# One attention visit moved from block 4 to block 5, and one weight split moved ahead of another, in a fused recurrence and two MLPs

## The chip, the cores and the metric

The kernel runs on one core of one Trainium2 chip. The metric is the time on the device in microseconds (us), the median of three runs. A core has a matrix engine (TensorE, in rows PE, its weight loads PEld), a vector engine (VectorE, DVE), an engine for activations and copies (ScalarE, ACT), a general one (GpSimd, POOL), and SyncE (SP), which here only issues transfers. Each works through its own list of instructions in order, and they wait for each other on semaphores.

## What is computed

A gated linear recurrence over 768 steps (4 batches, 8 heads of 48 columns) is followed by two MLPs over its 3072 output rows of 384 columns, all in float32:

```python
f = 1.0 / (1.0 + np.exp(-f_logit))
for t in range(S):
    state = f[:, :, t, :, None] * state + np.einsum('bhd,bhe->bhde', k[:, :, t], v[:, :, t])
    y[:, :, t] = np.einsum('bhd,bhde->bhe', q[:, :, t], state)
...
gate = 1.0 / (1.0 + np.exp(-(x @ w_gate)))          # first MLP, d_ff 1536
x = gate * (x @ w_val) @ w_out
...
h = x @ w_in                                        # second MLP, d_ff 2048
out = h * (1.0 / (1.0 + np.exp(-1.702 * h))) @ w_out
```

## The kernel before

**Products.** Every matrix product of the MLPs is made as three: each operand is split into a rounded part (`_hi`) and the rest (`_lo`), and `products` (L1323 to L1325) multiplies hi by hi, lo by hi and hi by lo. A weight piece is split in two steps: a cast that writes `w_hi` (on ScalarE in `w1_first_part`, L772; the first pieces on GpSimd), and a subtraction on VectorE that writes `w_lo` (`first_w1_second_part`, L1075, for the thirds of pieces 0 and 1; `w1_second_part`, L1085, for the whole pieces from 2 on).

**Blocks.** The first MLP runs in blocks of 128 columns of d_ff, 12 to a group of rows; the first group, g = 0, has 256 rows, so its 12 blocks are q = 0 to 11, and each of them uses a weight piece for the first time. In block q TensorE does `hidden` (the gate product, 9 matmuls, then the value product, 9 matmuls), then perhaps a *visit*, then `out` of block q-1 (9 matmuls). ScalarE does the sigmoid of the gate (L889), then, when VectorE has multiplied it by the value (L1138), the cast to `act_hi` (L897); VectorE subtracts for `act_lo` (L1157). TensorE's gate product of block q waits for the sigmoid of block q-1 (`sig_done`), because both use the same accumulator bank; its value product waits for the multiplication of block q-1 in the same way. Its `out` waits for `act_lo`.

**Visits.** The recurrence is worked off in units between the products of the first MLP. A visit (`visit`) is TensorE's share of a unit: a transposition of keys, scores, outputs of the unit before and its sums. Around it ScalarE turns `f` into the gate (`forget`, L798), copies the transposed keys (`take_k`, L810) and copies a unit's outputs (`take_y`, four copies, L826); VectorE runs two scans ahead of the visit (`begin_decay`, L1002, and `end_decay`, L1013), masks scores (L1035), updates and decays the state (L1044, L1027), and adds the second half of the outputs (`add_y`, L1052); GpSimd scales keys and queries (L697, L683). A visit waits until the visit before it has had its outputs added (`wait_y` in `visit`). The table VISIT_AT says in which blocks visits stand, PREPARE_AT where the scans stand and FORGET_AT where `forget` stands.

**Weights.** ScalarE also issues the load of each weight piece into a buffer of four slots: `load_w1(t)` waits until the piece that had its slot is split. In block 0 it issues pieces 4 and 5, in block q piece q+5. The wait of piece 5 is that all of piece 1 is split, the last third of it included:

```python
def wait_w1(eng, t):
    if t > 1:
        eng.wait_ge(w1_split, t - 1)
    else:
        wait_first_w1(eng, t, W_PARTS - 1)
...
if t >= 4:
    wait_w1(act, t - 4)
act.dma_start(w1_staged(t), w1[:, t * PIECE1:(t + 1) * PIECE1]).then_inc(w1_loaded[t % 4], 16)
```

ScalarE's order in a block of the first group is: sigmoid, cast to `act_hi`, `take_k`, `take_y` and `forget` where the block has them, the cast of piece q+3 to `w_hi`, the load of piece q+5, and then the sigmoid of the next block.

Of the kernel before, what the change touches and what calls it, by code (L numbers as in the profile page):

```python
# [16 lines left out]
def gla_moe_moe2(nc, q_t, k_t, f_t, v_n, v_t, w1, w2, out_t, x_dram, x2_dram):  # L17
# [38 lines left out]
    VISITS = [(None, n, (), None) for n in range(UG)] + [(None, None, (), n) for n in range(UG)]  # L56
# [7 lines left out]
    VISIT_AT = {}  # L64
    first = BEFORE_MLP
    for g in range(NG1 - 1):
        for j in (0, 1, 3, 4, 6, 8) if g == 0 else (0, 1, 3, 4, 5, 7, 8, 9):
            VISIT_AT[g, j] = first
            first += 1
    assert first == len(VISITS)  # L70
# [14 lines left out]
    with ExitStack() as ctx:  # L85
# [9 lines left out]
        def wait(eng, s, value):  # L95

            if value > 0:
                eng.wait_ge(s, value)
# [314 lines left out]
        def hidden_ps(b, h):  # L413

            return att_ps[:, 0, :] if h else up_ps[:, b.j % 2, :]
# [76 lines left out]
        with nc.Block() as block:  # L492
# [263 lines left out]
            def _(act):  # L756
# [127 lines left out]
                for q, b in enumerate(BLOCK):  # L884
                    if b.first_mlp:
                        act.wait_ge(gate_ready, q + 1)
                    wait(act, act_split, q - 1)
                    if b.first_mlp:
                        act.activation(act_f[:, b.t, 0:b.n], up_ps[:, 0, 0:b.n], ACT.Sigmoid).then_inc(sig_done, 1)  # L889
                    else:  # L890
                        for h, at in enumerate(parts_of(b)):
                            act.wait_ge(hid_ready, q - BLOCKS1 + h + 1)
                            act.activation(act_f[:, b.t, at], hidden_ps(b, h)[:, at], ACT.Sigmoid, scale=1.702).then_inc(sig_done, 1)  # L893
                    wait(act, act_used, q - 1)
                    for h, at in enumerate(parts_of(b)):
                        act.wait_ge(mul_done, q + h + 1)
                        act.copy(act_hi[:, b.t, at], act_f[:, b.t, at]).then_inc(act_hi_done, 1)  # L897
                    turned = made = None
                    if b.first_mlp and (b.g, b.j) in VISIT_AT:
                        turned, _, _, made = VISITS[VISIT_AT[b.g, b.j]]  # L900
                    if turned is not None:
                        take_k(turned)
                    if q == 0:
                        for n in range(UG):
                            take_state(n)
                    if b.q == 3:

                        take_y(made)
                    if b.first_mlp and (b.g, b.j) in FORGET_AT:
                        forget(FORGET_AT[b.g, b.j])  # L910
                    if made is not None and b.q != 3:
                        take_y(made)
                    if made is not None:
                        if b.g:
                            load_v(made + 4)
                    if q == 0:
                        load_w1(4)
                    if b.first_mlp and b.g == 0:
                        if b.j + AHEAD < J1:
                            w1_first_part(b.j + AHEAD)  # L920
                        if b.j + 5 < J1:
                            load_w1(b.j + 5)
                    if b.first_mlp and b.g < NG1 - 1 and b.j == SPLIT_AT1:
                        x_first_part(b.group + 1)
                    if b.group >= NG1 - 1 and b.group < NG1 + NB - 1 and b.j == SPLIT_AT2:
                        x_first_part(b.group + 1)
                    if b.group == NG1 - 1:
                        for t in range(J2):
                            if w2_free_at[t] + 1 == b.j:
                                w2_first_part(t)  # L930
                    if b.group == NG1 and b.j == 0:
                        for t in range(J2):
                            if w2_free_at[t] + 1 > J1 - 1:
                                w2_first_part(t)
# [46 lines left out]
            def _(dve):  # L981
# [40 lines left out]
                def decay_state(n):  # L1022

                    u = Unit(n)
                    wait_state(dve, n - UG)
                    dve.wait_ge(after_done, n + 1)
                    dve.tensor_tensor(state[:, u.p, :, :], state[:, u.p, :, :],  # L1027
                                      chunks(after_of(n))[:, :, 1].unsqueeze(2).to_broadcast([P, CH, D]),
                                      ALU.mult).then_inc(state_decayed, 1)
# [41 lines left out]
                def first_w1_second_part(t, m):  # L1071

                    piece, at = part_of(t, m), slice(m * PART, (m + 1) * PART)
                    dve.wait_ge(first_w1_hi_done, t * W_PARTS + m + 1)
                    dve.tensor_tensor(w_lo[:, piece], w1_staged(t)[:, at], w_hi[:, piece].bitcast(F32),  # L1075
                                      ALU.subtract).then_inc(first_w1_split, 1)

                def w1_second_part(t):

                    piece = slice(t * PIECE1, (t + 1) * PIECE1)  # L1080
                    if t < AHEAD:
                        dve.wait_ge(first_w1_hi_done, 2 * W_PARTS + 1)
                    else:
                        dve.wait_ge(w1_hi_done, t - AHEAD + 1)
                    dve.tensor_tensor(w_lo[:, piece], w1_staged(t), w_hi[:, piece].bitcast(F32),  # L1085
                                      ALU.subtract).then_inc(w1_split, 1)
# [47 lines left out]
                for q, b in enumerate(BLOCK):  # L1134
                    if b.first_mlp:
                        dve.wait_ge(sig_done, q + 1)
                        dve.wait_ge(value_ready, q + 1)
                        dve.tensor_tensor(act_f[:, b.t, 0:b.n], act_f[:, b.t, 0:b.n], up_ps[:, 1, 0:b.n],  # L1138
                                          ALU.mult).then_inc(mul_done, 1)
                    else:  # L1140
                        for h, at in enumerate(parts_of(b)):
                            dve.wait_ge(sig_done, q + h + 1)
                            dve.tensor_tensor(act_f[:, b.t, at], act_f[:, b.t, at], hidden_ps(b, h)[:, at], ALU.mult).then_inc(mul_done, 1)  # L1143
                    if b.q == 0:
                        first_w1_second_part(1, 1)
                        first_w1_second_part(0, 2)

                    v = VISIT_AT.get((b.g, b.j)) if b.first_mlp else None
                    ahead = PREPARE_AT.get((b.g, b.j), UNITS) if b.first_mlp else UNITS
                    if ahead < UNITS:  # L1150
                        begin_decay(ahead)
                    if v is not None:
                        after_visit(v)

                    for h, at in enumerate(parts_of(b)):
                        dve.wait_ge(act_hi_done, q + h + 1)
                        dve.tensor_tensor(act_lo[:, b.t, at], act_f[:, b.t, at], act_hi[:, b.t, at].bitcast(F32),  # L1157
                                          ALU.subtract).then_inc(act_split, 1)
                    if b.j == 0 and b.group:
                        take_out(b.group - 1)  # L1160

                    if b.q == 3:

                        add_y(VISITS[v][3], v)
                    if 0 < b.q < J1 and b.j + 2 < J1:
                        w1_second_part(b.j + 2)
                    if b.q == 0:
                        decay_state(UG)
                        first_w1_second_part(1, 2)
                    if ahead < UNITS:  # L1170
                        end_decay(ahead)
                        decay_state(ahead)
                    if b.q == 0:
                        w1_second_part(b.j + 2)
                    if v is not None and VISITS[v][3] is not None and b.q != 3:
                        add_y(VISITS[v][3], v)
                    if b.first_mlp and b.g < NG1 - 1 and b.j == SPLIT_AT1:
                        x_second_part(b.group + 1)
                    if b.group >= NG1 - 1 and b.group < NG1 + NB - 1 and b.j == SPLIT_AT2:
                        x_second_part(b.group + 1)  # L1180
                    if b.group == NG1 and b.j == SPLIT_AT2:
                        least_of_rows()
                    if b.group == NG1 and b.j == SPLIT_AT2 + 4:
                        flag()
# [291 lines left out]
```

## Time and profile before

| | us |
|---|---|
| median of 3 runs (lowest, highest) | 929.75 (929.75, 929.99) |
| the profiled execution | 929.93 |
| its span, first to last instruction | 928.2 |
| TensorE busy in the span | 919.3 |

The profiled execution lies 0.18 us above the median, and 1.7 us of it lie outside the span. The mean granted clock of TensorE was 0.998 of full speed. Busy time is not efficiency: it says only that TensorE had a matmul in hand. Where it had none, a row shows in square brackets how long it was idle and who released it.

### The profile page before, as it was taken

To read this page: it belongs to the slowest core of one execution; us is meant where nothing else is said; L and a number is where in the kernel's file an instruction comes from. 1 tells how busy PE (TensorE), PEld (TensorE's weight loads), DVE (VectorE), ACT (ScalarE), POOL (GpSimd) and SP (SyncE) were. 2 spreads that over 40 slices of the span, in tenths; PEclk is the share of its full clock that TensorE was granted. 3 is DMA by queue.
4 is the path that set the end of the run, shared out by engine and by line. 5 is a ranking of instruction groups with operands and counts; after the bars stand their busy time and mean duration, and the time that the engine had idled before them with its cause. 6 is when DMAs were issued, how large, how long until landed. Compare 5 with 4: busy or idle time off the path is not lost.

```text
span 928.2 us, 17950 instructions
## 1 busy us (share of the span) xinstructions
PE 919.3 (99%) x7183; PEld 774.4 (83%) x7183; DVE 432.9 (47%) x796; ACT 327.9 (35%) x711; POOL 137.3 (15%) x182
## 2 busy tenths in 40 slices
PE   9999999999999999999999999999999999999997
PEld 7899988888888888888888888888888888888886
DVE  7987664465437445543422243443443443433433
ACT  3654433332334333232334432332332332332232
POOL 6322221122102211211024400000000000000000
PEclk9999999999999999999999999999999999999999
DMA  9844332213212321310143220100200200200001
GB/s 198 232 116 98 85 73 61 48 31 84 58 45 54 74 48 41 80 42 10 58 117 91 79 69 1 36 33 1 68 1 1 68 1 0 68 1 1 35 0 37
DMA packets 109079, 52.15 MB, mean 56 GB/s; under 512 B 96064, under 2 KB 101056, under 8 KB 108992
## 3 DMA queue, kind: packets, MB, share of 16 engines
q1 hardware_dynamic: 95392, 41.35, 17.7%
q10 hardware_dynamic: 13600, 9.61, 4.1%
q8 instruction: 59, 0.97, 0.5%
q14 instruction: 28, 0.23, 0.1%
HBM read 37.16 MB, written 9.44 MB: 50 GB/s over the span
## 4 chain that ended last, share of the span: by engine, by line
PE 96%; DVE 1%; issue 1%; ACT 1%; POOL 0%; ACTq 0%; DVEq 0%; POOLq 0%
PE all_ps L1323 30%; PE all_ps L1325 29%; PE all_ps L1324 29%; PE all_ps L1286 2%; PE all_ps L1297 1%; PE all_ps L1306 1%; PE all_ps L1250 1%; PE all_ps L1316 1%; PE all_ps L1239 1%; PE all_ps L1235 0%; PE all_ps L1359 0%; DVE w_lo L1075 0%; DVE after_prod L1002 0%; ACT w_hi L772 0%; DVE w_lo L1085 0%
## 5 line engine op out<-in xcount | busy, mean ns | idle before, releaser
L1323 PE MATMUL all_ps<-x_hi,w_hi 128*128 128x512 f32 (+1 forms) x795 | 294.3, 370 | 1.3 <-DVE w_lo L1085 0.6
L1325 PE MATMUL all_ps<-x_hi,w_lo 128*128 128x512 f32 (+1 forms) x795 | 293.4, 369 | 0.0
L1324 PE MATMUL all_ps<-x_lo,w_hi 128*128 128x512 f32 (+1 forms) x795 | 293.4, 369 | 0.0
L1323 PE MATMUL all_ps<-act_hi,w_hi 128*128 128x512 f32 (+1 forms) x543 | 208.2, 383 | 0.0
L1325 PE MATMUL all_ps<-act_hi,w_lo 128*128 128x512 f32 (+1 forms) x543 | 203.4, 375 | 0.0
L1324 PE MATMUL all_ps<-act_lo,w_hi 128*128 128x512 f32 (+1 forms) x543 | 203.1, 374 | 0.0
L897 ACT CAST act_hi<-act_f 128x512 fp32r<-128x512 f32 (+1 forms) x181 | 106.9, 591 | 244.0 <-DVE act_f L1138 166.9
L1323 PEld LDWEIGHTS all_ps<-x_hi,w_hi 128*128 128x128 f32 x795 | 149.8, 188 | 27.3 <-issue 0.8
L1325 PEld LDWEIGHTS all_ps<-x_hi,w_lo 128*128 128x128 f32 x795 | 149.8, 188 | 25.2
L1324 PEld LDWEIGHTS all_ps<-x_lo,w_hi 128*128 128x128 f32 x795 | 149.8, 188 | 25.1
L1157 DVE TENSOR_TENSOR act_lo<-act_f,act_hi 128x512 fp32r<-128x512 f32 (+1 forms) x181 | 118.4, 654 | 83.7 <-ACT act_hi L897 83.5
L1138 DVE TENSOR_TENSOR act_f<-act_f,all_ps 128x512 f32<-128x512 f32 (+1 forms) x84 | 51.2, 610 | 203.7 <-PE all_ps L1325 203.4
L1143 DVE TENSOR_TENSOR act_f<-act_f,all_ps 128x512 f32<-128x512 f32 (+1 forms) x97 | 66.1, 682 | 167.5 <-ACT act_f L893 167.4
L893 ACT ACTIVATE act_f<-all_ps 128x512 f32<-128x512 f32 (+1 forms) x97 | 57.5, 593 | 187.3 <-PE all_ps L1325 187.3
L1323 PEld LDWEIGHTS all_ps<-act_hi,w_hi 128*128 128x128 f32 x543 | 102.0, 188 | 19.7
L1325 PEld LDWEIGHTS all_ps<-act_hi,w_lo 128*128 128x128 f32 x543 | 102.1, 188 | 18.6
L1324 PEld LDWEIGHTS all_ps<-act_lo,w_hi 128*128 128x128 f32 x543 | 102.2, 188 | 17.2
L889 ACT ACTIVATE act_f<-all_ps 128x512 f32<-128x512 f32 (+1 forms) x84 | 45.0, 536 | 131.0 <-PE all_ps L1325 130.8
L697 POOL TENSOR_TENSOR k_dec<-k_raw,after_prod 128x256 f32<-128x256 f32 x44 | 39.6, 899 | 275.5 <-issue 273.4
L826 ACT COPY y_t<-all_ps 48x128 f32<-48x128 f32 x176 | 45.7, 260 | 15.7 <-DVE state L1044 13.5
L715 POOL TENSOR_TENSOR w_lo<-stage,w_hi 128x768 fp32r<-128x768 f32 x16 | 29.2, 1839 | 83.4 <-ACT w_hi L779 83.4
L1013 DVE TENSOR_TENSOR_SCAN to_prod<-gate,starts 128x264 f32<-128x264 f32 x44 | 40.2, 913 | 0.0
(96 smaller groups left out, 529.2 us busy)
## 6 DMA issues: line engine op xcount, KB each, us to landing
stage<-w SPq DMA_DIRECT2D x16, 384.0 KB, 3.2
x_dram<-final SPq DMA_DIRECT2D x36, 128.0 KB, 2.6
x_raw<-x_dram SPq DMA_DIRECT2D x6, 768.0 KB, 4.9
out_t<-final SPq DMA_DIRECT2D x17, 256.0 KB, 2.2
f_raw<-f_t SPq DMA_DIRECT2D x90, 48.0 KB, 2.1
k_raw<-k_t SPq DMA_DIRECT2D x88, 48.0 KB, 2.2
q_raw<-q_t SPq DMA_DIRECT2D x88, 48.0 KB
stage<-w ACTq DMA_DIRECT2D x6, 576.0 KB, 4.3
```

The source lines that it names most:

```text
L697: pool.tensor_tensor(by_chunk(k_dec[:, n % 4, :]), k, chunks(after_of(n))[:, :, 2:], ALU.mult).then_inc(k_dec_done, 1)
L826: last = act.copy(y[rows[i], :, r, :], banks(v)[rows[r], i, STATE_COL:STATE_COL + BLOCKS * C].rearrange("p (c t) -> p c t", c=BLOCKS))
L889: act.activation(act_f[:, b.t, 0:b.n], up_ps[:, 0, 0:b.n], ACT.Sigmoid).then_inc(sig_done, 1)
L893: act.activation(act_f[:, b.t, at], hidden_ps(b, h)[:, at], ACT.Sigmoid, scale=1.702).then_inc(sig_done, 1)
L897: act.copy(act_hi[:, b.t, at], act_f[:, b.t, at]).then_inc(act_hi_done, 1)
L1013: dve.tensor_tensor_scan(to_of(n), gate_of(n), starts[:, u.s, :], 1.0, ALU.mult, ALU.max).then_inc(scan_done, 1)
L1138: dve.tensor_tensor(act_f[:, b.t, 0:b.n], act_f[:, b.t, 0:b.n], up_ps[:, 1, 0:b.n], ALU.mult).then_inc(mul_done, 1)
L1143: dve.tensor_tensor(act_f[:, b.t, at], act_f[:, b.t, at], hidden_ps(b, h)[:, at], ALU.mult).then_inc(mul_done, 1)
L1157: dve.tensor_tensor(act_lo[:, b.t, at], act_f[:, b.t, at], act_hi[:, b.t, at].bitcast(F32), ALU.subtract).then_inc(act_split, 1)
L1323: pe.matmul(dst, w_hi[:, at:at + P], m_hi, start=first, stop=False)
L1324: pe.matmul(dst, w_hi[:, at:at + P], m_lo, start=False, stop=False)
L1325: return pe.matmul(dst, w_lo[:, at:at + P], m_hi, start=False, stop=last)
```

## The change

In the first group the fourth visit stands in block 5 in place of block 4; the others stay. The two special orders that held for block 3 (ScalarE copies the outputs before `forget`, VectorE adds them before it splits weights) now hold for block 5 and no longer for block 3. And in block 0 VectorE splits the whole third piece (index 2) first, then the last third of the second piece (index 1), and decays the state last; before, it was state, last third, third piece.

```diff
-        for j in (0, 1, 3, 4, 6, 8) if g == 0 else (0, 1, 3, 4, 5, 7, 8, 9):
+        for j in (0, 1, 3, 5, 6, 8) if g == 0 else (0, 1, 3, 4, 5, 7, 8, 9):
...
-                    if b.q == 3:
+                    if b.q == 5:
...
                         take_y(made)
...
-                    if made is not None and b.q != 3:
+                    if made is not None and b.q != 5:
                         take_y(made)
...
                     if b.q == 0:
+
+                        w1_second_part(b.j + 2)
+                        first_w1_second_part(1, 2)
                         decay_state(UG)
-                        first_w1_second_part(1, 2)
                     if ahead < UNITS:
                         end_decay(ahead)
                         decay_state(ahead)
-                    if b.q == 0:
-                        w1_second_part(b.j + 2)
```

VectorE's list around the end of block 0. The 128x384 row is a third of piece 1, the 128x1152 row the whole piece 2, and L1157 is `act_lo` of block 0. Before:

```order
L1157 TENSOR_TENSOR act_lo<-act_f,act_hi 128x256
L1027 TENSOR_TENSOR state<-state,after_prod 128x192
L1075 TENSOR_TENSOR w_lo<-stage,w_hi 128x384
L1085 TENSOR_TENSOR w_lo<-stage,w_hi 128x1152
L1138 TENSOR_TENSOR act_f<-act_f,all_ps 128x256
```

And now:

```order
L1157 TENSOR_TENSOR act_lo<-act_f,act_hi 128x256
L1085 TENSOR_TENSOR w_lo<-stage,w_hi 128x1152
L1075 TENSOR_TENSOR w_lo<-stage,w_hi 128x384
L1027 TENSOR_TENSOR state<-state,after_prod 128x192
L1138 TENSOR_TENSOR act_f<-act_f,all_ps 128x256
```

The whole piece moved to the front, and the last third of piece 1 now stands behind it.

ScalarE's list from block 3's `act_hi` (first row) to block 5, the difference:

```order
 L897 CAST act_hi<-act_f 128x256
 L810 COPY k_rows<-all_ps 128x224
-L826 COPY y_t<-all_ps 48x2x64 x4
-L798 ACTIVATE gate<-f_raw 128x4x64
+L798 ACTIVATE gate<-f_raw 128x4x64
+L826 COPY y_t<-all_ps 48x2x64 x4
 L772 CAST w_hi<-stage 128x1152
 L765 DMA stage<-w 128x1152
 L889 ACTIVATE act_f<-all_ps 128x256
 L897 CAST act_hi<-act_f 128x256
-L810 COPY k_rows<-all_ps 128x224
-L826 COPY y_t<-all_ps 48x2x64 x4
```

In block 3 the same instructions stand ahead of the sigmoid of block 4 (L889), in another order. In block 4 the copies of the visit are gone; they stand in block 5 now.

## Rows read from the trace of the kernel before

**Rows 1.** The page: busy time, share of the span, instructions.

```profile
PE 919.3 (99%) x7183; PEld 774.4 (83%) x7183; DVE 432.9 (47%) x796; ACT 327.9 (35%) x711; POOL 137.3 (15%) x182
```

**Rows 2.** Waits of TensorE, 15 to 60 us: total, times, longest.

```profile
PE all_ps L1286 <- issue: 0.6, 1, 0.6
PE all_ps L1323 <- DVE w_lo L1085: 0.6, 1, 0.6
PE all_ps L1323 <- ACT act_f L889: 0.5, 1, 0.5
```

**Rows 3.** Timeline of TensorE: start, duration (us), line, [idle before <- releaser].

```profile
23.50 0.28 PE L1325 MATMUL all_ps<-x_hi,w_lo 128*128 128x256 f32 x1
...
27.29 0.39 PE L1323 MATMUL all_ps<-x_hi,w_hi 128*128 128x256 f32 x1 [0.57 <-DVE w_lo L1085]
...
32.98 0.35 PE L1250 MATMUL all_ps<-ident,k_dec 112*128 112x112 f32 x2
...
34.27 0.38 PE L1323 MATMUL all_ps<-act_hi,w_hi 128*128 128x256 f32 x1
...
35.45 0.28 PE L1323 MATMUL all_ps<-x_hi,w_hi 128*128 128x256 f32 x1
...
37.61 0.36 PE L1250 MATMUL all_ps<-ident,k_dec 112*128 112x112 f32 x2
38.54 0.44 PE L1286 MATMUL all_ps<-scores,v_raw 64*48 64x64 f32 x16 [0.57 <-issue]
...
40.72 0.28 PE L1323 MATMUL all_ps<-x_hi,w_hi 128*128 128x256 f32 x1
...
44.60 0.36 PE L1323 MATMUL all_ps<-x_hi,w_hi 128*128 128x256 f32 x1 [0.48 <-ACT act_f L889]
```

**Rows 4.** Timeline of VectorE, blocks 0 to 4.

```profile
25.15 0.35 DVE L1027 TENSOR_TENSOR state<-state,after_prod 128x192 f32<-128x192 f32 x1
25.42 0.55 DVE L1075 TENSOR_TENSOR w_lo<-stage,w_hi 128x384 fp32r<-128x384 f32 x1
25.89 1.34 DVE L1085 TENSOR_TENSOR w_lo<-stage,w_hi 128x1152 fp32r<-128x1152 f32 x1
27.16 0.41 DVE L1138 TENSOR_TENSOR act_f<-act_f,all_ps 128x256 f32<-128x256 f32 x1
...
31.34 0.41 DVE L1138 TENSOR_TENSOR act_f<-act_f,all_ps 128x256 f32<-128x256 f32 x1
31.68 0.89 DVE L1002 TENSOR_TENSOR_SCAN after_prod<-gate,starts 128x264 f32<-128x264 f32 x1
...
33.01 1.84 DVE L1085 TENSOR_TENSOR w_lo<-stage,w_hi 128x1152 fp32r<-128x1152 f32 x1
...
35.64 0.41 DVE L1138 TENSOR_TENSOR act_f<-act_f,all_ps 128x256 f32<-128x256 f32 x1
...
37.91 0.42 DVE L1052 TENSOR_TENSOR y_t<-y_t,all_ps 128x256 f32<-128x256 f32 x1 [0.92 <-ACT y_t L826]
...
39.81 0.42 DVE L1138 TENSOR_TENSOR act_f<-act_f,all_ps 128x256 f32<-128x256 f32 x1 [0.21 <-ACT act_f L889]
40.15 0.70 DVE L1002 TENSOR_TENSOR_SCAN after_prod<-gate,starts 128x264 f32<-128x264 f32 x1
```

**Rows 5.** Timeline of ScalarE; ACTq is its sequencer's transfer issue.

```profile
26.00 0.37 ACTq L765 DMA_DIRECT2D stage<-w  x1
26.41 0.39 ACT L889 ACTIVATE act_f<-all_ps 128x256 f32<-128x256 f32 x1
...
36.13 0.41 ACT L897 CAST act_hi<-act_f 128x256 fp32r<-128x256 f32 x1 [2.48 <-DVE act_f L1138]
...
39.39 0.38 ACT L889 ACTIVATE act_f<-all_ps 128x256 f32<-128x256 f32 x1
...
44.08 0.38 ACT L889 ACTIVATE act_f<-all_ps 128x256 f32<-128x256 f32 x1
```

**Rows 6.** Timeline of GpSimd, the key scaling of unit 6.

```profile
32.70 0.93 POOL L697 TENSOR_TENSOR k_dec<-k_raw,after_prod 128x256 f32<-128x256 f32 x1 [0.69 <-issue]
```

More of the change, by code:

```diff
@@ L1160, in _ @@
                         take_out(b.group - 1)
-                    if b.q == 3:
+                    if b.q == 5:
                         add_y(VISITS[v][3], v)
@@ L1172, in _ @@
                         decay_state(ahead)
-                    if b.q == 0:
-                        w1_second_part(b.j + 2)
-                    if v is not None and VISITS[v][3] is not None and b.q != 3:
+                    if v is not None and VISITS[v][3] is not None and b.q != 5:
                         add_y(VISITS[v][3], v)
```

## The prediction

> **What bounds the kernel.** I read the page first: TensorE is busy for 919.3 of 928.2 us [rows 1]. All work of this change leaves TensorE's instructions the same in number and size, so it can only change how long TensorE stands idle, and only in the blocks that it touches. Next I read TensorE's waits between 15 and 60 us: three of half a microsecond each [rows 2]. The timeline puts them in place [rows 3]. At 27.29 the gate product of block 2 begins after 0.57 us idle, released by the split of the third piece. At 38.54 the visit of block 4 begins its output product after 0.57 us; what released it is the output addition of the visit before, which ended on VectorE at 37.91 + 0.42 = 38.33 [rows 4]. At 44.60 the gate product of block 6 begins after 0.48 us, held by the sigmoid of block 5, which ended at 44.08 + 0.38 = 44.46 [rows 5]. Together 1.62 us: that is the most that can be gained here, 0.17% of the time. What matters in this stretch is therefore not TensorE but the two lists behind it, VectorE's and ScalarE's.
>
> **Lengths that I use** [rows 3]: hidden of a block 37.61 - 35.45 = 2.16; a visit 34.27 - 32.98 = 1.29; `out` behind a visit 35.45 - 34.27 = 1.18; `out` straight behind hidden is 9 matmuls at 2.16 / 18 = 0.12, so 1.08. TensorE starts 44.60 - 44.46 = 0.14 after a sigmoid's end, VectorE's multiplication 39.81 - 39.77 = 0.04 after it [rows 4, 5].
>
> **First edit: block 0's splits.** Piece 2 is split at once behind `act_lo`, at 25.15 in place of 25.89 [rows 4]; with a pitch of 27.16 - 25.89 = 1.27 the next instruction starts at 26.42. Its wait at TensorE would fall to almost nothing. But the last third of piece 1 moves from 25.42 to 26.42, and so its end from 25.97 to 26.97. ScalarE's load of piece 5 waits for just that: it was issued at 26.00, 0.03 behind [rows 5], and the sigmoid of block 1, which stands behind the load in ScalarE's list, began at 26.41. Its product had been there since 23.50 + 0.28 = 23.78 [rows 3], so nothing but the list held it. I conclude that the load's wait holds the sigmoid: load at 27.00, sigmoid at 27.41 to 27.80. Then TensorE's gate product of block 2, which waits for this sigmoid, starts at 27.94, not 27.29: **+0.65**. The multiplication of block 1 starts at 27.84, not 27.16: +0.68. The Trainium skill, page "DMA: Bandwidth & Descriptors", section "Anatomy of one DMA — SWDGE (gpsimd) path", states that a transfer's semaphore wait is made by the issuing engine's sequencer before dispatch; it speaks against this edit in the same way as the row does, and without it the sum would be that of rival 1.
>
> VectorE had no gap from 27.16 to the multiplication of block 3 at 35.64 (no row of the stretch shows idle time ahead of it [rows 4]), so it carries the 0.68 through: multiplication of block 2 at 32.02, of block 3 at 36.32. TensorE's value product of block 3 waits for the former, so TensorE is 0.68 late too, and begins hidden of block 4 at 36.13. The later load of piece 5 costs nothing more: issued at 27.00, it is cast at 32.9.
>
> **Second edit: the visit leaves block 4.** From block 3's multiplication to block 4's sigmoid ScalarE's list takes 39.39 - 35.64 = 3.75 [rows 4, 5]; `forget` and the output copies only change places. So that sigmoid starts at 36.32 + 3.75 = 40.07 and ends at 40.45. TensorE ends hidden of block 4 at 38.29 and `out` at 39.37, and now has no visit to do (1.29 plus its wait of 0.57). It waits for the sigmoid until 40.59: **a new wait of 1.22**. The old one at the visit goes (-0.57), since the addition has a whole block's time. Block 5: 40.59 + 2.16 + 1.29 + 1.18 = 45.22 for the gate product of block 6, where the sigmoid of block 5 is long done (-0.48). Before it was 44.60: so far **+0.62**. By terms 0.65 + 1.22 - 0.57 - 0.48 = 0.82, and the 0.2 between is what the matmuls behind each of the removed waits cost extra, and rounding; I go by the starts.
>
> **What is late next.** Block 4 now has scans and no mask or state update between them, as block 2 had before. There the list from one multiplication to the next took 35.64 - 31.34 = 4.30, and a 128x1152 split in it took 1.84 in place of 1.34 while GpSimd scaled keys from 32.70 [rows 4, 6]; the scan at 31.68 took 0.89, while that of block 4 took 0.70 [rows 4], which I take: 4.30 - 0.19 = 4.11, and 3.61 without the collision. Here the alignment is the same (scaling starts 0.13 after the scan's end), so I take the collision. The Trainium skill, "SBUF — State Buffer", section "Who interferes with whom", has VectorE instructions with two inputs in SBUF lock out GpSimd instructions that read it, and the reverse; rule and row agree in kind, and by the rule the split would be held until the scaling's end, 33.63 - 33.01 = 0.62, for the 0.50 of the row.
>
> Multiplication of block 4 at 40.49, of block 5 at 40.49 + 4.11 = 44.60, sigmoid of block 6 at 44.60 + 3.75 = 48.35, done 48.73, before TensorE asks at 45.22 + 2.16 + 1.29 + 1.18 = 49.85. Multiplication of block 6 at 48.77; block 6 has scans and a visit, as block 4 had before, whose list took 44.08 - 39.81 = 4.27; sigmoid of block 7 at 53.04 to 53.42, TensorE 53.56. It asks at 49.85 + 2.16 + 1.08 = 53.09: **a wait of 0.47**, none without the collision. Before, the same product began at 44.60 + 7.87 = 52.47 or some 0.07 later. So the shift is then 53.56 - 52.5 = **+1.06**, between +0.6 and +1.2. Block 7 has neither scans nor visit, so ScalarE catches up with 2 us to spare, and from there on TensorE only carries the shift to the end. Against the profiled execution: 929.93 + 1.06 = 930.99; the median lies 0.18 lower, so **930.8 us**.
>
> **Rivals.** A measurement of this kernel tells a change from none from about 0.2% on, 1.9 us: under 927.9 or over 931.6.
>
> 1. *The load's wait doesn't hold the sigmoid.* For it: the sigmoid's own inputs are ready. Against it: 26.00 and 26.41 in a row. Then block 2 starts at 26.80 + 0.14 = 26.94, 0.35 early, but TensorE meets VectorE's unchanged multiplication of block 2 and is back on its old times. Sigmoid of block 4 ends at 39.77, TensorE 39.91 after the same wait of 1.22, block 6 at 44.54 (-0.06), and the late wait of 0.47 comes as above: +0.4, 930.15 us. Chance 0.15.
> 2. *All three waits go.* The sigmoid of block 4 would have to be ready by 39.37 or before, over a microsecond earlier than ScalarE's list gives it. -1.62: 928.1 us, still not told from no change. Chance 0.07.
> 3. *Measurably slower.* VectorE's list is TensorE's bound from block 1 to block 6, and each further collision with GpSimd adds 0.5 [rows 4, 6], the whole of which goes to the sigmoids. All GpSimd work here moves along with VectorE, so alignments mostly stay; but the scaling of unit 5 and the output additions of block 3 get new neighbours. It decides from two further collisions on: 1.06 + 1.0 = 2.06, 931.8 us. Chance 0.07.
> 4. *The waits merely change places*, and the sum is within 0.4 of nothing, because blocks 3 and 4 take less on ScalarE than their old lists say. 929.8 us. Chance 0.10.
>
> **How the numbers follow.** My forecast has 0.61, with its own range 930.2 to 931.3 (no collision and a shorter list, to one more collision). The range 929.4 to 931.5 takes in rivals 1 and 4 and leaves out 2 and 3. Faster by over 0.2% would need more than all idle time there is: 0.02. Slower: rival 3 and the upper edge of the forecast, 0.08. No change that can be told: 0.90.
>
> **What would show it.** The load row of ScalarE at about 27.0 and the sigmoid at 27.4 (rival 1: 26.0 and 26.4); TensorE's gate product of block 2 at 27.9, released by a sigmoid and not by a split; a wait of about 1.2 us at 40.6, released by a sigmoid; none at block 5's visit; a wait of 0 to 0.5 at 53.6, and in VectorE's rows a split of 1.8 us near 42. The prediction is wrong if these add up to something else than +0.6 to +1.5, or if TensorE's rows behind 60 us don't keep the shift; or if pauses of 1.2 us cost it granted clock, which no row here shows.

## The result, and the profile after

| | before | after |
|---|---|---|
| median (lowest, highest), 20 runs each | 929.95 (929.40, 931.40) | 931.50 (930.04, 932.89) |
| ratio, 95% interval | | 1.0014 (1.0008 to 1.0021) |
| the profiled execution, its span | 929.93, 928.2 | 930.04, 928.3 |

The changed kernel is slower, by 0.7 to 2.0 us (0.08 to 0.21%), most likely 1.3. Its profiled execution is the fastest of its 20 runs, and its span is only 0.1 us longer than that of before. So spans must not be compared as they stand: block 0's first product begins at 18.64 us in the trace of before and at 17.84 in that of after. The change has no part in this. The kernel's first matmuls (L1239, ahead of all other work of TensorE, and the same in every version) took 5.86 us in the trace of before and 4.80 in that of after. I therefore measure each trace from block 0's first product to the last matmul (the **stretch**): before 922.94 - 18.64 = 904.30, after 923.28 - 17.84 = 905.44, +1.14. Of this +1.07 has come by block 8's first product (33.89 us behind block 0's before, 34.96 after); from there to the last matmul it is 870.41 and 870.48 us, so behind block 8 TensorE only carries the shift, as forecast. The mean granted clock is 0.999 of full speed after, 0.998 before: the pauses of 1.2 us cost no clock.

Waits of TensorE between 15 and 60 us, after; total, times, longest. The three waits of [rows 2] are gone, and one releaser has taken their place (the second line is a wait in block 0, which the trace of before has too, of 0.21 us):

```profile
PE all_ps L1323 <- ACT act_f L889: 2.4, 3, 1.2
PE all_ps L1323 <- DVE x_lo L1068: 0.2, 1, 0.2
```

Timeline of TensorE, after: block 0's first product, the product of block 2, `out` of block 3, the product of block 5, the visit of block 5, and the products of blocks 6 and 8 (compare [rows 3]).

```profile
17.84 0.47 PE L1323 MATMUL all_ps<-x_hi,w_hi 128*128 128x256 f32 x1
...
27.29 0.36 PE L1323 MATMUL all_ps<-x_hi,w_hi 128*128 128x256 f32 x1 [1.20 <-ACT act_f L889]
...
37.65 0.28 PE L1323 MATMUL all_ps<-act_hi,w_hi 128*128 128x256 f32 x1
...
39.82 0.35 PE L1323 MATMUL all_ps<-x_hi,w_hi 128*128 128x256 f32 x1 [0.94 <-ACT act_f L889]
...
42.05 0.35 PE L1250 MATMUL all_ps<-ident,k_dec 112*128 112x112 f32 x2
...
44.51 0.28 PE L1323 MATMUL all_ps<-x_hi,w_hi 128*128 128x256 f32 x1
...
52.80 0.36 PE L1323 MATMUL all_ps<-x_hi,w_hi 128*128 128x256 f32 x1 [0.26 <-ACT act_f L889]
```

The split no longer releases block 2, a sigmoid does, after 1.20 us in place of 0.57. The visit and block 6 have no bracket: those two waits are gone. Blocks 5 and 8 have new ones. ScalarE's side of it, after:

```profile
26.38 0.33 ACTq L765 DMA_DIRECT2D stage<-w  x1
26.76 0.38 ACT L889 ACTIVATE act_f<-all_ps 128x256 f32<-128x256 f32 x1 [0.62 <-DVE w_lo L1075]
...
39.29 0.38 ACT L889 ACTIVATE act_f<-all_ps 128x256 f32<-128x256 f32 x1
...
52.27 0.38 ACT L889 ACTIVATE act_f<-all_ps 128x256 f32<-128x256 f32 x1
```

The sigmoid of block 1 stands idle for 0.62 us, and its releaser is the 128x384 split, on which it doesn't depend at all: it is the load ahead of it in the list, at 26.38, that waits for the split. VectorE, after, from the new order in block 0 on:

```profile
24.53 1.35 DVE L1085 TENSOR_TENSOR w_lo<-stage,w_hi 128x1152 fp32r<-128x1152 f32 x1
25.80 0.55 DVE L1075 TENSOR_TENSOR w_lo<-stage,w_hi 128x384 fp32r<-128x384 f32 x1
...
27.18 0.42 DVE L1138 TENSOR_TENSOR act_f<-act_f,all_ps 128x256 f32<-128x256 f32 x1 [0.56 <-ACT act_f L889]
...
35.67 0.41 DVE L1138 TENSOR_TENSOR act_f<-act_f,all_ps 128x256 f32<-128x256 f32 x1
...
41.19 1.85 DVE L1085 TENSOR_TENSOR w_lo<-stage,w_hi 128x1152 fp32r<-128x1152 f32 x1
...
43.83 0.41 DVE L1138 TENSOR_TENSOR act_f<-act_f,all_ps 128x256 f32<-128x256 f32 x1
```

The split ends at 25.80 + 0.55 = 26.35, the load goes at 26.38. At 41.19 stands the split of 1.85 us that block 4 was forecast to get from the collision with GpSimd, whose key scaling ran beside it:

```profile
40.88 0.95 POOL L697 TENSOR_TENSOR k_dec<-k_raw,after_prod 128x256 f32<-128x256 f32 x1 [4.56 <-issue]
```

### The profile page after: what moved, and what is told of

It is laid out like the page before. It is cut to its first block, busy times and chain, and to the rows that moved or that the text cites. A ratio compares the mean times of both kernels' runs of the same rounds, so it can differ in the third digit from the quotient of the medians.

```text
span 928.3 us, 17950 instructions
## 1 busy us (share of the span) xinstructions
PE 918.7 (99%) x7183; PEld 773.8 (83%) x7183; DVE 433.8 (47%) x796; ACT 327.9 (35%) x711; POOL 138.7 (15%) x182
## 4 chain that ended last, share of the span: by engine, by line
PE 94%; DVE 2%; issue 1%; ACT 1%; SPq 1%; DMA 0%; POOL 0%; ACTq 0%; DVEq 0%; POOLq 0%
PE all_ps L1323 30%; PE all_ps L1325 29%; PE all_ps L1324 29%; PE all_ps L1286 2%; PE all_ps L1297 1%; PE all_ps L1306 1%; PE all_ps L1250 1%; PE all_ps L1316 1%; DVE after_prod L1002 0%; DMA stage<-w 0%; SPq L574 0%; ACT w_hi L772 0%; DVE w_lo L1085 0%; DVE w_lo L1075 0%; DVE to_prod L1013 0%
## 5 line engine op out<-in xcount | busy, mean ns | idle before, releaser
L1157 DVE TENSOR_TENSOR act_lo<-act_f,act_hi 128x512 fp32r<-128x512 f32 (+1 forms) x181 | 118.5, 655 | 83.1 <-ACT act_hi L897 83.0
L889 ACT ACTIVATE act_f<-all_ps 128x512 f32<-128x512 f32 (+1 forms) x84 | 45.0, 536 | 131.8 <-PE all_ps L1325 130.9
```

## The experiments

Twelve kernels, with 11 runs of each in its median; the kernel before was run 33 times beside each of the three sets (1 to 4, 5 to 8, 9 to 12). "Stretch" is each trace's first product of block 0 to last matmul, against 904.30 of before, and "to block 8" the part of it up to block 8's first product, against 33.89.

| run | median (before beside it) | ratio, 95% interval | block 0 starts | last matmul | stretch | to block 8 |
|---|---|---|---|---|---|---|
| 1 changed kernel again | 931.35 (930.26) | 1.0011 (1.0002 to 1.0020) | 18.52 | 923.89 | +1.07 | +0.91 |
| 2 splits only | 930.49 (930.26) | 1.0005 (0.9996 to 1.0014) | 18.28 | 923.30 | +0.72 | +0.68 |
| 3 visit only | 930.64 (930.26) | 1.0003 (0.9994 to 1.0012) | 18.51 | 923.15 | +0.34 | +0.26 |
| 4 changed, load of piece 5 late | 930.38 (930.26) | 1.0001 (0.9992 to 1.0010) | 18.11 | 922.74 | +0.33 | +0.27 |
| 5 table entry only | 930.64 (930.38) | 1.0003 (0.9994 to 1.0012) | 18.26 | 923.79 | +1.23 | +1.15 |
| 6 visit only, keys scaled later | 930.88 (930.38) | 1.0005 (0.9996 to 1.0014) | 18.79 | 922.93 | -0.16 | -0.17 |
| 7 visit only, scans in block 3 | 930.00 (930.38) | 0.9996 (0.9987 to 1.0005) | 18.47 | 923.23 | +0.46 | +0.33 |
| 8 changed, load late, scans in block 3 | 930.25 (930.38) | 0.9999 (0.9990 to 1.0008) | 18.20 | 923.83 | +1.33 | +0.47 |
| 9 changed, f loaded first | 931.77 (930.17) | 1.0020 (1.0011 to 1.0029) | 18.96 | 924.27 | +1.01 | +0.92 |
| 10 before, f loaded first | 930.39 (930.17) | 1.0000 (0.9991 to 1.0009) | 17.92 | 923.25 | +1.03 | +1.00 |
| 11 as 7, f loaded first | 929.96 (930.17) | 1.0001 (0.9992 to 1.0010) | 18.04 | 922.08 | -0.26 | -0.34 |
| 12 as 8, f loaded first | 930.37 (930.17) | 1.0004 (0.9994 to 1.0013) | 18.86 | 922.41 | -0.75 | -0.86 |

The intervals of the times are nearly 1 us to either side; only runs 1 and 9 differ from before by more. What tells the others apart are their traces, one execution each. From block 8's first product to the last matmul all of them but run 8 took 870.42 to 870.57 us (before 870.41, after 870.48). So nothing behind block 8 depends on the version, and two stretches can differ by 0.16 us for no reason of theirs; the last column is free of that.

### Run 1: the changed kernel once more

> The changed kernel as it is, once more. Theory L (ScalarE's load of piece 5 holds the sigmoid of block 1, and the sigmoid of block 4 is no longer covered): over the kernel before by 0.9 to 1.5 us in the median, TensorE waits of about 1.2 us ahead of the gate product of block 2 and about 1.0 us ahead of that of block 5. Rival H (the longer median comes from the kernel's first 18 us, which begin the first block later or earlier from run to run): the two waits are there, but the time from the start of block 0 to the end differs between runs by far less than the totals do.

Measured: +1.0 us by the ratio, +1.07 in the stretch, waits of 1.19, 0.95 and 0.26. Both halves of the expectation hold: the theory's waits are there, and block 0 starts 0.68 us later than in the trace of after, which is most of the difference of their spans (929.3 and 928.3). The late start comes from the kernel's first matmuls once more: they took 5.74 us here and 4.80 in the trace of after.

### Run 2: only the order of the splits

```diff
                     if b.q == 0:
+                        w1_second_part(b.j + 2)
+                        first_w1_second_part(1, 2)
                         decay_state(UG)
-                        first_w1_second_part(1, 2)
...
-                    if b.q == 0:
-                        w1_second_part(b.j + 2)
```

> The kernel before with only the order of block 0's splits changed (piece 2, last third of piece 1, state), visits as before. Theory L: +0.7 us, all from the wait ahead of block 2 (1.2 us, released by a sigmoid), carried through by VectorE. Rival (the split order is free and the visit is the whole cost): 0, wait ahead of block 2 below 0.4 us.

Measured: +0.72 in the stretch. The waits of TensorE in its timeline:

```profile
27.56 0.35 PE L1322 MATMUL all_ps<-x_hi,w_hi 128*128 128x256 f32 x1 [1.20 <-ACT act_f L889]
...
38.85 0.44 PE L1285 MATMUL all_ps<-scores,v_raw 64*48 64x64 f32 x16 [0.57 <-issue]
...
44.91 0.35 PE L1322 MATMUL all_ps<-x_hi,w_hi 128*128 128x256 f32 x1 [0.48 <-ACT act_f L889]
```

The wait ahead of block 2 is that of after; the other two are those of [rows 2] to a hundredth. Block 2 begins 0.63 us later behind block 0 than before, and block 8 0.68: the delay made in block 0 is carried through. In this trace the rival that the order is free falls; the median alone (+0.23, interval from -0.4 to +1.3 us) couldn't have told.

### Run 3: only the visit, with its special order

```diff
-        for j in (0, 1, 3, 4, 6, 8) if g == 0 else (0, 1, 3, 4, 5, 7, 8, 9):
+        for j in (0, 1, 3, 5, 6, 8) if g == 0 else (0, 1, 3, 4, 5, 7, 8, 9):
...
-                    if b.q == 3:
+                    if b.q == 5:
...
-                    if made is not None and b.q != 3:
+                    if made is not None and b.q != 5:
```

> The kernel before with only the fourth visit moved to block 5, together with the special order of block 3 moved to block 5. Theory L: +0.4 us: the waits at the visit (0.57) and ahead of block 6 (0.48) go, waits of about 1.2 us ahead of block 5 and of up to 0.5 us ahead of block 8 come. Rival (the visit is the whole cost): +1.1 to +1.5 us. With the run above it also tells whether the two costs add up to that of the changed kernel.

Measured: +0.34 in the stretch, and the waits

```profile
27.18 0.39 PE L1323 MATMUL all_ps<-x_hi,w_hi 128*128 128x256 f32 x1 [0.58 <-DVE w_lo L1085]
...
39.69 0.36 PE L1323 MATMUL all_ps<-x_hi,w_hi 128*128 128x256 f32 x1 [0.94 <-ACT act_f L889]
...
52.66 0.36 PE L1323 MATMUL all_ps<-x_hi,w_hi 128*128 128x256 f32 x1 [0.27 <-ACT act_f L889]
```

Block 2 waits as before, blocks 5 and 8 as after. The two edits add up: up to block 8 0.68 + 0.26 = 0.94, and both together gave 0.91 in run 1 and 1.07 in the trace of after. (The whole stretches give 0.72 + 0.34 = 1.06 against 1.07; that this agrees to a hundredth is luck, since behind block 8 they differ by more than that.)

### Run 4: the load of piece 5 behind the sigmoid

```diff
+                    if q == 1:
+                        load_w1(5)
                     wait(act, act_used, q - 1)
...
-                        if b.j + 5 < J1:
+                        if 0 < b.j and b.j + 5 < J1:
                             load_w1(b.j + 5)
```

> The changed kernel with ScalarE's load of piece 5 issued behind the sigmoid of block 1 in place of ahead of it. Theory L: the wait ahead of block 2 falls from 1.2 to 0.1 to 0.3 us and the sigmoid of block 1 begins as soon as the cast ahead of it is over; the time falls by 0.6 us against the changed kernel, to +0.4 us over before. Rival (the sigmoid is held by something else, its product or the vector engine): no change, the wait stays at 1.2 us.

Measured: +0.33 in the stretch, 0.74 less than run 1. ScalarE's timeline:

```profile
24.69 0.42 ACT L798 ACTIVATE gate<-f_raw 128x256 f32<-128x256 f32 x1 [1.34 <-DMA f_raw<-f_t]
24.69 0.40 ACTq L765 DMA_DIRECT2D stage<-w  x1
25.13 1.16 ACT L772 CAST w_hi<-final 128x1152 fp32r<-128x1152 f32 x1
26.20 0.38 ACT L889 ACTIVATE act_f<-all_ps 128x256 f32<-128x256 f32 x1
26.47 0.34 ACTq L765 DMA_DIRECT2D stage<-w  x1
```

The sigmoid starts when the cast ahead of it is over, and now ahead of the load. That shows the mechanism: the same two splits in the same order cost nothing (+0.33, with the visit alone +0.34) once the sigmoid no longer stands behind the load's wait. The wait ahead of block 2 was still 0.53, not 0.1 to 0.3: here the f of unit 5 landed late, held `forget` for 1.34 us and thereby the cast and the sigmoid. This is a second thing that can hold the same sigmoid, and it led to runs 9 to 12. With the same late load and f in time, run 12 has the wait that was expected here, 0.18 us:

```profile
27.13 0.35 PE L1325 MATMUL all_ps<-x_hi,w_hi 128*128 128x256 f32 x1 [0.18 <-ACT act_f L889]
```

### Run 5: the table entry alone

```diff
-        for j in (0, 1, 3, 4, 6, 8) if g == 0 else (0, 1, 3, 4, 5, 7, 8, 9):
+        for j in (0, 1, 3, 5, 6, 8) if g == 0 else (0, 1, 3, 4, 5, 7, 8, 9):
```

> Only the table entry changed (fourth visit in block 5); the special order stays with block 3 and block 0's splits stay as before. Theory L: the special order matters little, since in block 3 it only exchanges two things on ScalarE: from the first product of block 0 to that of block 8 +0.2 to +0.4 us over before, as with the visit and the special order moved together. Rival: without the special order in block 5 the output addition comes later and the visit of block 6 waits for it by 0.3 us or more: +0.6 us.

Measured: +1.23 in the stretch and +1.15 to block 8, a miss, but not by the rival: the visit of block 6 had no wait. The f of unit 5 landed later still,

```profile
25.76 0.42 ACT L798 ACTIVATE gate<-f_raw 128x256 f32<-128x256 f32 x1 [2.15 <-DMA f_raw<-f_t]
```

and TensorE waited 1.30 us ahead of block 2. From block 2's first product (27.76) to block 8's (53.30) it took 25.54 us, run 3 took 52.66 - 27.18 = 25.48. So the special order is worth nothing to TensorE that these traces show, though block 2 was late in one of them for another reason. To ScalarE in block 3 it is worth 0.13 us: from block 3's multiplication to the next sigmoid it took 3.76 with the old order here and 3.63 with the new one in run 3.

### Run 6: no collision in block 4

```diff
                 def decay(n):
+                    if n == 7:
+                        pool.wait_ge(scan_done, n + 1)
```

> The visit-only kernel in which GpSimd scales unit 7's keys only after VectorE's second scan, so that it doesn't run beside the split of piece 6 in block 4. Theory C (the collision makes the late wait ahead of block 8): that split falls from 1.85 to 1.35 us, the multiplication of block 5 comes 0.5 us earlier and the wait of 0.27 us ahead of block 8 goes: 0.25 us less than the visit-only kernel. Rival (the wait ahead of block 8 is ScalarE's own list, whatever GpSimd does): it stays.

VectorE's multiplications of blocks 4 and 5 and the split between them:

```profile
39.85 0.42 DVE L1140 TENSOR_TENSOR act_f<-act_f,all_ps 128x256 f32<-128x256 f32 x1 [1.09 <-ACT act_f L891]
...
41.33 1.35 DVE L1087 TENSOR_TENSOR w_lo<-stage,w_hi 128x1152 fp32r<-128x1152 f32 x1
...
43.46 0.42 DVE L1140 TENSOR_TENSOR act_f<-act_f,all_ps 128x256 f32<-128x256 f32 x1
```

43.46 - 39.85 = 3.61 (the prediction's number without the collision), against 43.83 - 39.71 = 4.12 after (its number with it: 4.11). The wait of 0.27 ahead of block 8 went, as expected, and the stretch was 0.50 shorter than in run 3, where 0.25 was expected; the wait ahead of block 5, which this edit doesn't touch, was 0.11 shorter too. The median was not: +0.5 us by the ratio, with an interval that holds a gain as well as a loss.

### Runs 7 and 8: the scans of unit 6 in block 3

```diff
-            PREPARE_AT.update({(g, j): n + 5 for n, j in enumerate((1, 2, 4, 6, 8, 10))})
+            PREPARE_AT.update({(g, j): n + 5 for n, j in enumerate((1, 3, 4, 6, 8, 10))})
```

Run 7 is run 3 with this, run 8 is run 4 with this.

> The visit-only kernel with the scans of unit 6 moved from block 2 to block 3, which the later visit allows. Theory D (VectorE's list in blocks 1 to 3 sets when the sigmoid of block 4 comes): VectorE's list in block 2 gets 2 us shorter, the wait ahead of block 5 goes from 0.94 us to about 0, and the time from the first product of block 0 to that of block 8 falls by 1.0 us below that of the kernel before: 929.0 us. Rival (the work only changes its block, and the sum of VectorE's work up to block 5 decides): as the visit-only kernel, +0.3 us over before.

> The whole changed kernel with the load of piece 5 behind the sigmoid of block 1 and the scans of unit 6 in block 3. Theory D with L: as the run above or up to 0.3 us better (the third piece split first is then worth something, since nothing waits behind it): 1.0 to 1.3 us below before. Rival: VectorE's order in block 0 gives nothing, equal to the run above.

Both missed: forecast were 1.0 to 1.3 us less than before, measured +0.33 and +0.47 to block 8, and medians 0.38 and 0.13 us under before, with intervals that hold no change as well. In both, f was late again (at 25.76 and 25.41 with 2.06 and 1.93 us idle), and the gain was given away in blocks 2 and 3. The load of piece 4 stands behind `forget` in ScalarE's list, so in run 7 it was issued late too, at 25.77, and the cast of that piece waited for it for 1.47 us; that is the wait ahead of block 3. Run 7's waits of TensorE:

```profile
27.90 0.36 PE L1323 MATMUL all_ps<-x_hi,w_hi 128*128 128x256 f32 x1 [1.34 <-ACT act_f L889]
...
32.26 0.36 PE L1323 MATMUL all_ps<-x_hi,w_hi 128*128 128x256 f32 x1 [0.89 <-ACT act_f L889]
```

There is no wait left from there on: block 3's first product to block 8's took 52.69 - 32.26 = 20.43 us, before 52.53 - 30.63 = 21.90. Run 7 alone doesn't prove theory D by this, since TensorE came to block 5 late and so needed no wait. Run 12 settles it: there block 3 begins 11.98 us behind block 0 (before 11.99), VectorE's list from the multiplication of block 2 to that of block 3 takes 2.55 us in place of 4.30, and there is no wait ahead of block 5. It was VectorE's list in block 2 that made that wait. Run 8 had another late transfer besides, in the casts of a later group's rows (ScalarE idle 2.04 us for `x_raw<-y_t`), for which TensorE waited:

```profile
117.84 0.50 PE L1325 MATMUL all_ps<-x_hi,w_hi 128*128 128x512 f32 x1 [0.74 <-ACT act_f L889]
```

### Runs 9 to 12: unit 5's f loaded ahead of weight piece 2

```diff
-                sp.dma_start(w1_staged(2), w1[:, 2 * PIECE1:3 * PIECE1]).then_inc(w1_loaded[2], 16)
                 load_f(5)
+                sp.dma_start(w1_staged(2), w1[:, 2 * PIECE1:3 * PIECE1]).then_inc(w1_loaded[2], 16)
```

Made to the changed kernel (9), to the kernel before (10), to run 7 (11) and to run 8 (12).

> The changed kernel in which SyncE issues the load of unit 5's f ahead of the load of weight piece 2, not behind it. Theory F (in some executions that f lands up to 2 us late, holds ScalarE's list in block 0 and with it the sigmoid of block 1; in the others the load's wait holds it): f's row on ScalarE starts without idle time at about 3.1 us behind the sigmoid of block 0, the wait ahead of block 2 stays at 1.2 us, and the median falls by 0.3 to 0.6 us below the changed kernel, to +0.5 to +1.0 over before; the highest runs go. Rival (the spread comes from elsewhere): the runs spread over 2 us as before.

> The kernel before with the same exchange of loads. Theory F: equal to before in its quick executions, and without the slow ones: 0 to 0.4 us below before in the median, wait ahead of block 2 0.57 us. Rival (piece 2 now lands late instead): the split of piece 2 waits, and block 2 with it, +0.5 us or more.

> Visit in block 5, scans of unit 6 in block 3, splits of block 0 as in before, and the f load first. Theories D and F together: from the first product of block 0 to that of block 8 1.0 to 1.5 us less than before, and the same in the median: about 929.0 us, faster than before beyond the interval. Rival (the waits only move): within 0.3 us of before.

> The whole changed kernel with the load of piece 5 behind the sigmoid of block 1, the scans of unit 6 in block 3 and the f load first. Theory: as the run above, and the third piece split first brings block 2's first product forward by 0.3 us at most: 0 to 0.3 us below the run above. Rival: VectorE's list sets the time of block 3 in both, and the two are equal.

The row that theory F spoke of came out: in all four, `forget` started without idle time, 3.1 to 3.2 us behind the sigmoid of block 0 (in run 9 at 24.07, behind 20.89). What it promised for the medians did not: run 9 has the longest median of the twelve (931.77), and its runs still spread over 2.3 us. So the late f is real in the traces that show it, but nothing points to it as what makes the median of the changed kernel 1.5 us longer and not 1.1. Runs 9 and 10 are also the change itself once more, measured on kernels that both load f first: the medians differ by 1.38 us, and block 1's first product to block 8's takes 31.04 and 30.13 us, +0.91 (run 1 against before: 31.00 and 30.09, +0.91). Run 10's median didn't move either; in its trace block 0 itself waited 1.21 us for its rows, behind a weight load that GpSimd waited for (0.21 before; that is the +1.00 of its row in the table). In run 11 the rival of run 10 came true: piece 2 landed late and GpSimd's cast waited for it,

```profile
24.61 1.15 POOL L727 CAST w_hi<-stage 128x1152 fp32r<-128x1152 f32 x1 [2.17 <-DMA stage<-w]
```

and block 2 waited 1.07 us for the split. Block 3 waited 0.41 us more, since the load of piece 4, though issued at 23.37, held the cast of that piece until 29.53 (1.04 us idle). Still its stretch is 0.26 us shorter than that of before. The forecast for its median, about 929.0 and faster beyond the interval, was missed: 929.96, ratio 1.0001. Run 12 had these transfers in time, waits of 0.18 and 0.26 us only from block 1 to block 8, and the shortest stretch, 0.75 us less than before. Its median is 0.20 us over before. Three medians (runs 7, 8 and 11) are 0.1 to 0.4 us under that of before, all well inside their intervals: there is no version here that was measured to beat the kernel before.

## Why the prediction was right

**The shift.** Forecast +1.06 at block 8's first product, from the lists of [rows 3 to 6]; measured there were +0.91 in run 1 and +1.07 in the trace of after (whole stretches +1.07 and +1.14). The medians gave +1.55 (20 runs) and +1.09 (11 runs). The measured 931.50 lies 0.7 us over the forecast of 930.8: 0.2 of this because the median of before was 929.95 in 20 runs and not 929.75, and 0.5 in a shift that the traces don't show. It is on the upper edge of the range of 929.4 to 931.5 and outside the forecast's own 930.2 to 931.3, so that the range held it is in part luck; the mechanism and the shift of the traces are not. The chances named "no change that can be told" 0.90, and with 0.14% it is that by the bound of 0.2%; more runs than I had counted on do tell it from no change.

**Block 0's splits (+0.65).** Right in mechanism and size: load 0.03 us behind the split's end, sigmoid 0.38 behind the load, a wait of 1.20, and block 2 later behind block 0 by 0.62 in run 1 and 0.63 in run 2 (0.80 in the trace of after), gone when the load stands elsewhere (run 4). Rival 1 is refuted by that pair. The step that read it was the one that asked what else stands in ScalarE's list behind the instruction that waits for the moved split.

**The new wait ahead of block 5.** By the prediction's way of counting (from the end at 0.12 us a matmul) it was 39.82 - (37.65 + 1.08) = 1.09, forecast 1.22. The term that was off is ScalarE's list from block 3's multiplication to the next sigmoid: 39.29 - 35.67 = 3.62, not 3.75. The exchange of `forget` and the output copies saved 0.13, where I had counted it as nothing; with the old order left in place it was 3.76 (run 5). The brackets of the rows are 0.15 to 0.16 less than such a count, since they begin at the modelled end of the last matmul. The sum by terms in the prediction (0.82) mixed the two ways of counting, 1.22 by the one and 0.57 and 0.48 by the other; the sum by starts, which it went by, did not.

**The waits that went.** The visit of block 5 and block 6 have no idle time ahead of them, as forecast.

**The wait ahead of block 8.** Counted the same way 52.80 - (51.30 + 1.08) = 0.42, with `out` of block 6 at 51.30 in the trace of after; forecast 0.47. The collision was there (split of 1.85, forecast 1.84; multiplication to multiplication 4.12, forecast 4.11), and run 6 shows it as the cause.

**Rival 3** (more collisions) did not occur: up to block 8 VectorE's rows of after have splits of 1.84 and 1.85 us in blocks 2 and 4 only. **Rival 2** (all waits go) falls with the waits of 1.20 and 0.94. **Rival 4** was right only about the 0.13.

**Left out.** The prediction took TensorE's start of block 0 as fixed. In the traces it lies between 17.84 and 18.96, and what sets it is how long the kernel's first matmuls (L1239) take, 4.80 to 6.17 us: from their end block 0 follows after 11.09 to 11.10 us in twelve of the fourteen traces, and in the other two (after and run 4) after 11.35 and 11.59, because TensorE then waited for GpSimd's queries (0.19 and 0.43 us). They begin as matmuls of 0.58 us or more and end as matmuls of 0.35, and the place of that step differs from trace to trace; the rows give the granted clock as 1.00 throughout, so its cause stays open. From the last matmul to the end of the span the traces take 5.02 to 6.17 us. Of the part of the median's +1.55 that goes beyond 1.07 the runs show no cause; run 1's interval holds 1.07, as does that of the 20 runs, and whether it is chance or late transfers in executions without a trace stays open.

## What to carry to other kernels

When a producer's work is reordered, look up every waiter of the piece that moves back, the transfers above all: a load that waits in a compute engine's list holds whatever stands behind it there, and here that was the sigmoid that the whole pipeline waits for. A piece of work that is moved away from a place was perhaps the cover of another list: moving the visit removed two waits of half a microsecond and uncovered one of one. Where the ends of the span vary by more than the effect, compare traces from one fixed instruction to another, and no further than the change reaches; here that gave 0.68 + 0.26 = 0.94 against 0.91 and 1.07, which no median could have told.

## What the runs showed of the hardware

- The same small transfer, unit 5's f, was in time or up to 2.15 us late for ScalarE from one execution to the next: in ten traces with the unchanged order of loads it held `forget` in six (by 1.00 to 2.15 us).
- The kernel's first 16 matmuls, the same in all versions, took 4.80 to 6.17 us from trace to trace, and moved everything behind them by as much.
- Where a VectorE subtraction with both inputs in SBUF and an instruction of GpSimd overlapped, the one that had begun first kept its time, and the other grew. These are pairs of the trace of after:

```profile
28.35 0.69 POOL L697 TENSOR_TENSOR k_dec<-k_raw,after_prod 128x256 f32<-128x256 f32 x1 [4.49 <-issue]
28.66 0.66 DVE L1157 TENSOR_TENSOR act_lo<-act_f,act_hi 128x256 fp32r<-128x256 f32 x1
...
40.88 0.40 DVE L1157 TENSOR_TENSOR act_lo<-act_f,act_hi 128x256 fp32r<-128x256 f32 x1
41.77 1.32 POOL L703 COPY p_end<-after_prod 128x4 f32<-128x4 f32 x1
```

  In block 1 the key scaling came first and kept 0.69, and `act_lo` took 0.66 in place of 0.42. In block 4 both began at 40.88: `act_lo` kept 0.40, and the scaling took 0.95. The split began at 41.19 inside the scaling and took 1.85 in place of 1.35. GpSimd's small copy began at 41.77 inside the split and ended at 43.09, 0.05 behind it; where VectorE ran nothing with two inputs in SBUF beside it, it took 0.19 (run 6). The Trainium skill, "SBUF — State Buffer", section "Who interferes with whom", calls this an exclusive lock, in which the order of issue decides who is blocked. The rows agree in kind. In size the lock as the prediction used it is a little too much: by it the split would have grown by 0.62, measured were 0.50, and `act_lo` in block 1 by 29.04 - 28.66 = 0.38, measured were 0.24.
